# A later wait in the first up-projection, and announced jumps at the end of two engines' branches

**Profile.** One profiled execution on the slowest core, in us unless ns is written; L12 is line 12 of the kernel. 1 busy time (PEld: TensorE's weight loads), 2 busy tenths in 40 slices (PEclk: granted clock), 3 DMA queues, 4 the chain that ended last, 5 costly groups with the idle time before them and its releaser, 6 DMA issues.

```text
span 853.2 us, 13869 instructions
## 1 busy us (share of the span) xinstructions
PE 843.4 (99%) x4512; PEld 729.8 (86%) x4512; DVE 605.1 (71%) x1169; ACT 401.5 (47%) x739; POOL 172.0 (20%) x259
## 2 busy tenths in 40 slices
PE   7999999999999999999999999999999999999997
PEld 5777888888888888898999899989998998899886
DVE  6888699898888989876565565565565655656655
ACT  6999754448754549753324314314413423432410
POOL 6778100001100112222012112202202202202100
PEclk9999999999999999999999999999999999999999
DMA  7455630004840006825145135225315405403303
GB/s 257 142 160 157 156 99 1 1 0 97 190 109 0 0 0 130 163 53 114 24 100 117 34 83 117 48 69 117 64 53 117 84 33 117 102 21 62 68 10 142
DMA packets 25479, 72.72 MB, mean 85 GB/s; under 512 B 4320, under 2 KB 6240, under 8 KB 25440
## 3 DMA queue, kind: packets, MB, share of 16 engines
q0 software_dynamic: 10720, 33.82, 22.1%
q1 hardware_dynamic: 14432, 38.04, 13.0%
q10 hardware_dynamic: 288, 0.39, 0.1%
HBM read 35.28 MB, written 3.15 MB: 45 GB/s over the span
## 4 chain that ended last, share of the span: by engine, by line
PE 99%; DMA 0%; DVE 0%; issue 0%; SPq 0%
PE banks L917 31%; PE banks L843 27%; PE banks L812 15%; PE banks L622 15%; PE banks L637 3%; PE banks L708 3%; PE banks L681 3%; PE banks L714 1%; DMA pool<-kT 0%; PE banks L684 0%; DVE pool L1708 0%; SPq L392 0%; DVE row_min L1433 0%
## 5 line engine op out<-in xcount | busy, mean ns | idle before, releaser
L1708 DVE SCALAR_TENSOR_TENSOR pool<-banks,p_norm,pool 128x512 f32<-128x512 f32 x180 | 133.5, 748 | 66.7 <-PE banks L917 64.9
L917 PE MATMUL banks<-w_hi,g_lo 128*128 128x512 f32 x384 | 150.6, 392 | 0.0
L917 PE MATMUL banks<-w_lo,g_hi 128*128 128x512 f32 x384 | 150.5, 392 | 0.0
L917 PE MATMUL banks<-w_hi,g_hi 128*128 128x512 f32 x384 | 149.4, 389 | 0.0
L1238 ACT ACTIVATE g_hi<-pool 128x384 fp32r<-128x384 f32 x96 | 50.5, 526 | 190.7 <-DVE pool L1688 139.1
L843 PE MATMUL banks<-x_hi,w_lo 128*128 128x384 f32 x256 | 86.0, 336 | 0.0
L843 PE MATMUL banks<-x_hi,w_hi 128*128 128x384 f32 x256 | 85.9, 335 | 0.0
L843 PE MATMUL banks<-x_lo,w_hi 128*128 128x384 f32 x256 | 85.7, 335 | 0.0
L917 PEld LDWEIGHTS banks<-w_hi,g_lo 128*128 128x128 f32 x384 | 72.0, 188 | 15.1
L917 PEld LDWEIGHTS banks<-w_hi,g_hi 128*128 128x128 f32 x384 | 72.1, 188 | 13.9 <-issue 0.2
L917 PEld LDWEIGHTS banks<-w_lo,g_hi 128*128 128x128 f32 x384 | 72.1, 188 | 13.8
(11 more groups left out here) (144 smaller groups left out, 1770.5 us busy)
## 6 DMA issues: line engine op xcount, KB each, us to landing
w_raw<-weights SPq DMA_DIRECT2D x48, 512.0 KB, 4.3
w_lo<-w_raw POOLq DMA_DIRECT2D x48, 512.0 KB, 5.5
w_lo<-w_sum POOLq DMA_DIRECT2D x15, 384.0 KB, 4.0
pool<-v SPq DMA_DIRECT2D x8, 384.0 KB, 3.4
out<-pool SPq DMA_DIRECT2D x12, 256.0 KB, 2.2
pool<-kT SPq DMA_DIRECT2D x7, 400.0 KB, 5.0
pool<-qT SPq DMA_DIRECT2D x7, 384.0 KB, 4.3
w_lo<-pool POOLq DMA_DIRECT2D x2, 384.0 KB, 4.9
```

Source lines behind the costliest of these rows:

```text
L917: mm = pe.matmul(banks[:, bank, :], g[:, s, f * SUP + at:f * SUP + at + P], w_cols(w, p2 * SLOT + DOWN_AT[f], DM), start=(f == 0 and n == ...
L1708: dve.scalar_tensor_tensor(out=to, in0=d_bank, scalar=share, in1=to, op0=ALU.mult, op1=ALU.add)\
```

**Old kernel.**

- median of 3 runs: 854.89 us (854.89 to 855.15)
- profiled execution: time, span: 854.95 us, 853.2 us
- TensorE (PE) busy: 843.4 us, 99%
- weight load (PEld) busy: 729.8 us, 86%
- VectorE (DVE) busy: 605.1 us, 71%
- ScalarE (ACT) busy: 401.5 us, 47%
- GpSimd (POOL) busy: 172.0 us, 20%
- granted clock of TensorE: full in all 40 slices

**Reference program.**

```python
def _attn_ref(q, k, v, n_sink, window):          # q, k, v: (2, 8, 768, 64)
    scores = scale * np.matmul(q, k.transpose(0, 1, 3, 2))
    keep = is_sink | in_window                    # 4 sinks, window 128
    scores = np.where(keep, scores, -1000000000.0)
    a = np.exp(scores - np.max(scores, axis=-1, keepdims=True))
    a = a / (np.sum(a, axis=-1, keepdims=True) + 1e-09)
    return np.matmul(a, v)

def _moe_ref(x, w_in, w_out):                     # x: (1536, 512), w_in: (512, 2048)
    h = x @ w_in
    sp = np.where(h > 20.0, h, np.log1p(np.exp(np.minimum(h, 20.0))))
    return (h * np.tanh(sp)) @ w_out

def _moe2_ref(x, domain_probs, w1, w2):           # w1: (4, 512, 1024)
    p = domain_probs / (domain_probs.sum(-1, keepdims=True) + 1e-09)
    for e in range(E):
        out += p[:, e:e + 1] * (np.maximum(x @ w1[e], 0.0) @ w2[e])
```

**Patch.** The helper `up` takes an optional count `parts`. Where it is given, TensorE waits for `x_lo_done` to reach it before the matmuls of the last block of channels, k = 3; `start_up` itself waits only for the count of the block before that (the low parts of the first tokens of k = 2). At the end, TensorE and VectorE no longer use the If/Else of the language: the same two bodies are written out with an explicit compare-and-branch and an explicit jump to a common end. The jump that ends the windowed body is announced by a hint whose place is marked before the last pair step of `networks`. In the general body the jump has no hint. ScalarE, GpSimd and SyncE are unchanged.

```diff
-            def up(t, c, s, f, before):
+            def up(t, c, s, f, before, parts=None):
...
                 for k in range(CT):
+                    if k == CT - 1 and parts is not None:
+
+                        pe.wait_ge(x_lo_done, parts)
                     for n, (w, x) in enumerate(((w_hi, x_hi), (w_hi, x_lo), (w_lo, x_hi))):
...
                 pe.wait_ge(masked, CT * UNITS - 3 + f)
-                pe.wait_ge(x_lo_done, 2 + 2 * B * (CT - 1) + 1)
-                up(0, 0, f, f, False)
+                pe.wait_ge(x_lo_done, 2 + 2 * B * (CT - 2) + 1)
+                up(0, 0, f, f, False, 2 + 2 * B * (CT - 1) + 1)
...
                 final = PAIRS - 1
+                leaving = pe.mark_branch_hint_location()
                 pair_step(final, (FIRST + 2 * final) // RAW, 1, 1, final, 1)
                 for k in range(SUP_TILES):
                     tile_down(final, 1, 1, k)
+                return leaving
...
-            with pe.If(small == 1):
+            pe.br_cmp(small, 1, on_true="pe_window", on_false="pe_general", comp_op="IS_EQ")
+            with nc.body("pe_window", valid_engines=[mybir.EngineType.PE]):
                 window_attention()
-                networks()
-            with pe.Else():
+                leaving = networks()
+                pe.br("pe_end").branch_hint(leaving)
+            with nc.body("pe_general", valid_engines=[mybir.EngineType.PE]):
                 full_attention()
                 networks()
+                pe.br("pe_end")
+            nc.switch_bb("pe_end")
...
+                leaving = dve.mark_branch_hint_location()
                 pair_step(2 * PAIRS - 1, 1, E - 1, False)
                 for k in range(SUP_TILES):
                     evict(2 * PAIRS - 1, 1, E - 1, False, k)
+                return leaving
...
-            with dve.If(small == 1):
+            dve.br_cmp(small, 1, on_true="dve_window", on_false="dve_general", comp_op="IS_EQ")
+            with nc.body("dve_window", valid_engines=[mybir.EngineType.DVE]):
                 window_attention()
-                networks()
-            with dve.Else():
+                leaving = networks()
+                dve.br("dve_end").branch_hint(leaving)
+            with nc.body("dve_general", valid_engines=[mybir.EngineType.DVE]):
...
                 networks()
+                dve.br("dve_end")
+            nc.switch_bb("dve_end")
```

**Outcome.** Change in run time: -0.16%.

The changed kernel takes 853.68 us (median of 22 executions, 853.37 to 856.20) where the kernel before takes 855.12 us (22 executions). The ratio is 0.9984, with a 95% interval of 0.9978 to 0.9990: 1.4 us less. The profiled execution took 853.83 us with a span of 852.0 us; its busy times are those of before within 0.5 us, TensorE 843.3 us.

What follows compares the result with a forecast made beforehand. TensorE, busy 99% of the 853.2 us span, was taken to bound the kernel. From 854.89 us, 0.2 to 0.3 for the wait and 0.1 to 0.2 for the jumps, about 0.4 together, gave 854.5 us, range 853.7 to 855.1.

Steps and rivals of the forecast that it cites:

- Both terms of the sum: The moved wait at the first up-projection, 0.2 to 0.3 us, and the announced jumps at the end, 0.1 to 0.2 us.
- TensorE bounds the kernel and a gain at the first up-projection reaches the end: From the first up-projection on, TensorE waits for no other engine, so time gained starting those matmuls reaches the end one for one.
- the moved wait gives 0.2 to 0.3 us: First up-projection: waiting behind nine of twelve matmuls removes 0.21 us of idle and some of the slower first matmul.
- the store decides the end: Kernel's end: the last store, issued at 849.70 us, takes 3.0 us to land, at 852.7; 0.5 us then remains.
- Fetching earlier takes away nothing that ends last: Kernel's end: code fetches of 0.96 and 0.53 us run beside the last store; announcing the jumps gains 0.1 to 0.2 us.
- the announcements cost nothing: Before the last matmuls: the hints cost a few instructions in front of about 15 us of queued matmuls.
- The slower side: Earlier fetch displaces TensorE's next code, or branch layout exposes a fetch, about 1 us net, twice: 856.8 us; slower chance 0.04.

**Why the prediction was nearly right, and which terms were too small.**

The time was forecast at 854.5 us within 853.7 to 855.1, with a 0.90 chance of staying within 0.2%. It came out at 853.68 us, 0.16% less than before: within 0.2%, in the direction forecast, but 1.4 us less where 0.4 was forecast, and at the very edge of the range (853.7), which was wide enough only just. Both terms of the sum were too small, the second by far.

The main cause of the gain is TensorE's hint, by way of the last store. Before, TensorE left its branch by an unannounced jump that took 3.8 us, came out of it at 848.6 us, and fetched a next block of code, 16 KB, from 849.71 to 850.67 us, while the last 256 KB store but one was being written and the last was issued. One share of sixteen of the last store but one, 9 packets of 144, waited until this fetch was over. The last store's bulk was through by 851.4 us, but its own share came behind the late one, packet after packet until 852.3 us, and it landed after 3.0 us. With the hint the jump takes 0.35 us, the fetch behind it falls at 845.6 us, each of the last two stores has its 144 packets together, and the last lands in 2.3 us. TensorE's hint alone took the kernel from 855.08 to 854.03 us. VectorE's hint alone left it at 855.23, and the written-out branches without hints at 854.84. With both hints in place but TensorE's jump held until the fetch fell at 848.9 us, the kernel took 854.92 us and the store 3.5 us; held until 850.9 us, 855.83 and 4.0. The announced jump took 0.35 us there too. So it is the time of the fetch, not the length of the jump. That fetch and share queue on the same DMA engine is read from the counts and times of the packets; the records don't name the DMA engine.

The Trainium skill, Runtime: NRT & Kernel Launch, Instruction fetch mechanics, says that a taken branch to code outside the loaded window has to wait for a DMA of the target page. The trace agrees: TensorE's jump takes 3.8 us without the hint and 0.35 us with it. The same section has fetches of 16 KiB for each engine; here q8 carries blocks of 16 KB but q14, on which the fetches around VectorE's jump fall, blocks of 8 KB (21 packets, 0.17 MB in the changed kernel).

- That TensorE bounds the kernel and a gain at the first up-projection reaches the end: right. From the first up-projection to the last matmul it is 766.6 us, start to start, in the kernel before and in the changed one.
- That the moved wait gives 0.2 to 0.3 us: too small; it gives 0.46 us. From the first of the six transposes to the first matmul it is 1.09 us in each of four profiled executions without the later wait and 0.63 us in each of seven with it. The term was taken from the 0.21 us of idle in the row and a slower first matmul. That idle is counted from the modelled end of the transposes, and without the wait the matmul started 0.24 us before that end (81.55 against 81.79 us). The first matmul is not faster: 0.48 us where it was 0.47.
- That the store decides the end (landing at 852.7 us, then 0.5 us to close): right. In all eleven profiled executions the span ends 0.42 us after the landing, so the closing part did not change; it is 0.4, not 0.5 us.
- "Fetching earlier takes away nothing that ends last; at best the store's slowest packets and the closing 0.5 us gain some tenths", priced at 0.1 to 0.2 us: this is the step that failed. The rows had both numbers, a fetch of 0.96 us and a store of 3.0 us where the typical one of the page takes 2.2, and both were read as running side by side without touching. The fetch held back one share of sixteen of the store before, and with it the last. The stretch behind VectorE's last instruction averages 3.58 us over the four profiled executions with the late, unannounced jump and 2.73 us over the four with the announced one and the fetch before 846 us: 0.85 us.
- That the announcements cost nothing: right; the hint is a row of 54 ns at 821.1 us. It stands 27 us before the last matmul, not 15.
- The slower side, a hint that displaces code TensorE needs: nothing of it showed; TensorE lists no new wait, and q8 made 16 fetches instead of 17.

The two measured terms, 0.46 and 0.85 us, make 1.3 us of the 1.4 us of the medians. The profiled execution shows 1.1 us, among other things because its attention ran 0.15 us longer (transposes at 80.92 against 80.77 us); over all profiled executions they start between 80.7 and 81.5 us.

**What to carry to other kernels.**

Read the tail of a kernel as a race of DMA transfers: code fetches are DMA traffic too, and one that an engine starts when it leaves its branch can hold back the last store though that engine has long been done. Count a store's packets: where a sixteenth of them is missing and comes late, look for a code fetch just before. Announce such a jump, or have it happen early enough before the last store (here 3.3 us ahead of its issue was free and 1.7 us ahead still cost 0.3 us), and try the hint where the engine still fetches a block of code before it jumps. An idle time behind pipelined matmuls or transposes understated what the wait cost (0.21 against 0.46 us); measure from start to start.

**What the runs showed of the hardware that was not expected.**

- One code fetch of 16 KB, about 0.95 us when nothing is in its way, lengthened a 256 KB store from 2.1 to 2.4 us (four profiled executions) to 3.0 to 3.5 us (five) when it began within 0.5 us of the store's issue, to 2.6 us when it began 1.7 us ahead of it, and to 4.0 us when it began 1.1 us after it. What waits is one share of sixteen, 8 packets of 2 KB and one of 4 bytes, and it waits for the end of the fetch; the next store's share then comes behind it.
- A jump over the general body costs TensorE 3.8 us and VectorE 2.2 us after its last instruction, each with two fetches, one in the time of the jump and one behind it, which I take for the target and the block after it. With the hint TensorE's first, at 846.1 us in the kernel before, is missing. The second begins 0.7 to 1.4 us after the end of TensorE's jump in all eleven profiled executions, so it moves with the end of the jump.
- VectorE's hint one pair step ahead of the jump had no effect; nine pair steps ahead, with a fetch between, the jump was free. That a hint is followed only at the next fetch fits both, but the written-out steps were not run without the hint, so it is not shown.
